# Attention prologue and two expert layers: the low parts in one operation, other ticks for rounding, other first loads

**Profile.** One profiled execution on the slowest core, in us unless ns is written; L12 is line 12 of the kernel. 1 busy time (PEld: TensorE's weight loads), 2 busy tenths in 40 slices (PEclk: granted clock), 3 DMA queues, 4 the chain that ended last, 5 costly groups with the idle time before them and its releaser, 6 DMA issues.

```text
span 1110.0 us, 18336 instructions
## 1 busy us (share of the span) xinstructions
PE 1082.8 (98%) x5912; PEld 959.8 (86%) x5912; DVE 723.2 (65%) x1781; ACT 776.6 (70%) x1370; POOL 676.3 (61%) x831
## 2 busy tenths in 40 slices
PE   6997999999999999999999999999999999999998
PEld 4876998999988888888888888888888888899998
DVE  5995877878486878673767776755566766333332
ACT  5886887988586878783868777765666766455543
POOL 3556776777666666665566666664655554466564
PEclk9998999999999999999999999999999999999999
DMA  4223444344534443345343343344343222344442
GB/s 132 67 65 101 140 144 127 117 146 135 161 113 128 122 120 111 109 119 149 95 132 110 111 122 111 115 139 114 109 119 100 83 76 76 106 141 123 125 131 87
DMA packets 76847, 128.61 MB, mean 116 GB/s; under 512 B 8656, under 2 KB 26064, under 8 KB 76752
## 3 DMA queue, kind: packets, MB, share of 16 engines
q1 hardware_dynamic: 76320, 127.04, 39.6%
q10 hardware_dynamic: 432, 0.39, 0.2%
HBM read 122.68 MB, written 4.72 MB: 115 GB/s over the span
## 4 chain that ended last, share of the span: by engine, by line
PE 88%; DVE 6%; ACT 3%; issue 2%; DMA 1%; POOL 0%; ACTq 0%; DVEq 0%; POOLq 0%
PE bank L810 23%; PE bank L812 23%; PE bank L811 23%; PE scores L780 7%; PE turned L792 5%; PE pv L804 3%; PE pv L805 3%; DVE top L614 2%; PE turned L790 1%; DVE prob L627 1%; ACT prob L493 1%; DVE p_lo L644 1%; PE pv L802 1%; DMA tau_in<-tau 1%; DVE p_hi L649 0%
## 5 line engine op out<-in xcount | busy, mean ns | idle before, releaser
L410 POOL TENSOR_TENSOR w_lo<-w_raw,w_hi 128x512 fp32r<-128x512 f32 x320 | 413.9, 1300 | 173.3 <-ACT w_hi L487 168.9
L487 ACT ACTIVATE w_hi<-w_raw 128x512 fp32r<-128x512 f32 x320 | 199.6, 624 | 63.6 <-PE bank L812 63.5
L810 PE MATMUL bank<-x_hi,w_hi 128*128 128x512 f32 (+1 forms) x640 | 241.1, 377 | 1.8 <-DVE g_lo L683 1.2
L810 PE MATMUL bank<-g_hi,w_hi 128*128 128x512 f32 (+1 forms) x640 | 238.1, 372 | 1.1 <-DVE g_lo L683 1.0
L812 PE MATMUL bank<-x_hi,w_lo 128*128 128x512 f32 (+1 forms) x640 | 236.9, 370 | 0.0
L811 PE MATMUL bank<-x_lo,w_hi 128*128 128x512 f32 (+1 forms) x640 | 236.8, 370 | 0.0
L812 PE MATMUL bank<-g_hi,w_lo 128*128 128x512 f32 (+1 forms) x640 | 235.8, 368 | 0.0
L811 PE MATMUL bank<-g_lo,w_hi 128*128 128x512 f32 (+1 forms) x640 | 235.6, 368 | 0.0
L493 ACT ACTIVATE prob<-scores,edge 128x576 f32<-128x576 f32 x132 | 98.1, 743 | 118.9 <-DVE edge L620 118.5
L614 DVE TENSOR_REDUCE top<-scores 128x1 f32<-128x576 f32 x132 | 99.9, 757 | 92.9 <-PE scores L780 92.2
L509 ACT ACTIVATE p_hi<-turned 128x640 fp32r<-128x640 f32 x144 | 101.4, 704 | 55.7 <-PE turned L792 55.1
(11 more groups left out here) (69 smaller groups left out, 1685.7 us busy)
## 6 DMA issues: line engine op xcount, KB each, us to landing
w_raw<-weights SPq DMA_DIRECT2D x320, 256.0 KB, 2.7
k_raw<-k_in SPq DMA_DIRECT2D x64, 288.0 KB, 2.8
v_raw<-v_in SPq DMA_DIRECT2D x64, 160.0 KB, 2.6
yT<-y_out SPq DMA_DIRECT2D x12, 256.0 KB, 3.2
q_raw<-q_in SPq DMA_DIRECT2D x14, 192.0 KB, 2.9
q_raw<-q_in SPq DMA_DIRECT2D x16, 160.0 KB, 2.9
q_raw<-q_in SPq DMA_DIRECT2D x16, 128.0 KB, 2.8
q_raw<-q_in SPq DMA_DIRECT2D x16, 96.0 KB, 2.7
```

What stands on the lines that cost most here:

```text
L410: nc.gpsimd.tensor_tensor(w_lo[:, slot], w_raw[:, slot], f32(w_hi[:, slot]), ALU.subtract).then_inc(w_lo_ready, 1)
L487: nc.scalar.activation(w_hi[:, slot], w_raw[:, slot], ACT.Copy).then_inc(w_hi_ready, 1)
L810: nc.tensor.matmul(out, w_hi[:, slot, i], moving_hi, start=first, stop=False)
```

**Timings so far.**

| | before |
|---|---|
| median of 3 runs | 1110.7 us (1110.43 to 1111.66) |
| profiled execution | 1111.76 us, span 1110.0 us, mean granted clock 0.997 |
| TensorE busy | 1082.8 us, 98% |
| VectorE busy | 723.2 us, 65% |
| ScalarE busy | 776.6 us, 70% |
| GpSimd busy | 676.3 us, 61% |
| chain that ended last | PE 88%, DVE 6%, ACT 3%, issue 2%, DMA 1% |

**Reference program.**

```python
scores = scale * np.matmul(q, k.transpose(0, 1, 3, 2))
thresh = np.max(scores, axis=-1, keepdims=True) - tau
scores = np.where(scores >= thresh, scores, -1000000000.0)
scores = scores - np.max(scores, axis=-1, keepdims=True)
attn = np.exp(scores)
attn = attn / (np.sum(attn, axis=-1, keepdims=True) + 1e-09)
x = np.matmul(attn, v)                    # heads side by side: 2304 x 512
...
h = x @ w_in                              # 512 -> 2048
g = h * np.clip(h + 3.0, 0.0, 6.0) / 6.0
x = g @ w_out                             # 2048 -> 512
...
h = x @ w_in                              # second pair, own weights
r = np.maximum(h, 0.0)
y = (r * r) @ w_out
```

**Patch.** In the prologue one subtraction of 640 columns writes all low parts of a tile into p_lo, which has one chunk more; before, 512 columns went to p_lo and the low part of the last 64 keys to the lower rows of p_hi. The product with v has a pair of products on 64 rows for these keys in block 0, in place of one on 128 rows. The high parts of q and k are calls of their own, with ticks of their own. The first two heads are rounded ahead of the tick loop, v of those heads one tick later. The first q load goes out on SyncE ahead of k, and ScalarE no longer waits for tau at its start; lag is computed behind VectorE's part of the first head. ScalarE's, VectorE's and GpSimd's lists have another order, TensorE's eight keep_busy products stand behind the transposes and the product with v, the third early start of a unit comes one tick later, and the tiles of a block are spread over 58 slots.

```diff
 TICKS = LEAD + len(BLOCKS) * SLOTS + 1
-START_TICKS = [HEAD_TILES + ahead for ahead in (1, 2, 3)]
-BUSY_SLOTS = 56
+START_TICKS = [HEAD_TILES + ahead for ahead in (1, 2, 4)]
+BUSY_SLOTS = 58
 
...
         count = sum(JOBS[tile.job].block == block for tile in TILES)
-        rooms = [room(slot, block) for slot in range(56)]
+        rooms = [room(slot, block) for slot in range(58)]
         place = 0
...
         CHUNK.append(max(ADD[final] + (0 if n == 0 else 1), LEAD + (n - 1) * SLOTS + 25 if n else 0))
+SPLIT_Q = [-1 if h < 2 else SCORE[FINAL_TILE[h - 2]] + choose(FINAL_TILE[h-2], 2, 0) for h in range(HEADS)]
+SPLIT_K = [-1 if h < 2 else SCORE[FINAL_TILE[h - 2]] + choose(FINAL_TILE[h-2], 1, 0) for h in range(HEADS)]
 SPLIT_QK = [0 if h < 2 else SCORE[FINAL_TILE[h - 2]] + choose(FINAL_TILE[h-2], 1, 0) for h in range(HEADS)]
-SPLIT_V = [0 if h < 2 else VALUE[h - 2] + choose(FINAL_TILE[h-2], 1, 0) for h in range(HEADS)]
+SPLIT_V = [1 if h < 2 else VALUE[h - 2] + choose(FINAL_TILE[h-2], 2, 1) for h in range(HEADS)]
 
...
 UPPER_AT, CORR_AT = at_ticks(UPPER), at_ticks(CORR)
+SPLIT_Q_AT, SPLIT_K_AT = at_ticks(SPLIT_Q), at_ticks(SPLIT_K)
 SPLIT_QK_AT, SPLIT_V_AT = at_ticks(SPLIT_QK), at_ticks(SPLIT_V)
...
         p_hi = sb("p_hi", [P, 2, FULL + 1, SPAN], F32R)
-        p_lo = sb("p_lo", [P, 2, FULL, SPAN], F32R)
+        p_lo = sb("p_lo", [P, 2, FULL + 1, SPAN], F32R)
         corr = sb("corr", [P, SPAN])
...
         consts = sem("consts")
+        half_ready = sem("half_ready")
+        lag_ready = sem("lag_ready")
         ident_zero = sem("ident_zero")
...
 
+            sp.dma_start(q_raw[0][:, 0:JOBS[0].length], q_in[0, :, 0:JOBS[0].length]).then_inc(q_loaded[0], 16)
             load_qk(0)
...
                         empty_rows(p)
-                    for h in SPLIT_QK_AT[tick]:
-                        lower_qk(h)
                     if tick == LEAD - 6:
...
                             lower_unit(unit)
+                    for h in SPLIT_QK_AT[tick]:
+                        lower_qk(h)
                     for chunk in CHUNK_AT[tick]:
...
         def _(act):
-            def upper_qk(h):
+            def upper_q(h):
                 job, x = JOBS[h // 2], h % 2
...
                                      ACT.Copy).then_inc(q_hi_ready, 1)
+
+            def upper_k(h):
+                x = h % 2
+                if h >= 2:
+                    act.wait_ge(scores_ready, FINAL_TILE[h - 2] + 1)
                 act.wait_ge(k_loaded[x], 16 * (h // 2) + 16)
...
 
+            act.dma_start(q_raw[1][:, 0:JOBS[0].length], q_in[1, :, 0:JOBS[0].length]).then_inc(q_loaded[1], 16)
+            act.dma_start(tau_in[:], tau.partition_broadcast(P)).then_inc(tau_loaded, 16)
+            act.wait_ge(half_ready, 1)
+            nc.scalar.activation(act_t[:, 0, 0:1], half_col[:], ACT.Exp)
             for h in range(2):
-                act.dma_start(q_raw[h][:, 0:JOBS[0].length], q_in[h, :, 0:JOBS[0].length]).then_inc(q_loaded[h], 16)
-                if h == 0:
-                    act.dma_start(tau_in[:], tau.partition_broadcast(P)).then_inc(tau_loaded, 16)
-            act.wait_ge(consts, 6)
-            nc.scalar.activation(act_t[:, 0, 0:1], half_col[:], ACT.Exp)
+                upper_q(h)
+                upper_k(h)
+
             for tick in range(TICKS):
                 if tick < LEAD:
+                    if tick == LEAD - 6:
+                        for unit in range(3):
+                            upper_unit(unit)
                     for h in CORR_AT[tick]:
...
                         upper_prob(t)
-                    for h in SPLIT_QK_AT[tick]:
-                        upper_qk(h)
-                    if tick == LEAD - 6:
-                        for unit in range(3):
-                            upper_unit(unit)
                     for t in EXP_AT[tick]:
                         exponent(t)
+                    for h in SPLIT_V_AT[tick]:
+                        upper_v(h)
+                    for h in SPLIT_Q_AT[tick]:
+                        upper_q(h)
+                    for h in SPLIT_K_AT[tick]:
+                        upper_k(h)
                     for chunk in CHUNK_AT[tick]:
...
                         normalise(t)
-                    for h in SPLIT_V_AT[tick]:
-                        upper_v(h)
                 else:
...
                         gate(before[0], before[1], before[2])
-                    for t in EXP_AT[tick]:
-                        exponent(t)
                     for chunk in CHUNK_AT[tick]:
                         upper_x(chunk)
+                    for h in SPLIT_K_AT[tick]:
+                        upper_k(h)
                     for h in CORR_AT[tick]:
...
                         normalise(t)
-                    for h in SPLIT_QK_AT[tick]:
-                        upper_qk(h)
-                    for h in SPLIT_V_AT[tick]:
-                        upper_v(h)
+                    for t in EXP_AT[tick]:
+                        exponent(t)
                     now = slot_of(tick)
...
                         upper_unit(now[0] + 3)
+                    for h in SPLIT_V_AT[tick]:
+                        upper_v(h)
                     before = slot_of(tick - 1)
...
                         upper_g(before[0], before[1], before[3])
+                    for h in SPLIT_Q_AT[tick]:
+                        upper_q(h)
                     for t in UPPER_AT[tick]:
...
             nc.vector.memset(q_st[1][:, 0:REM].bitcast(F32), 0.0).then_inc(consts, 1)
-            nc.vector.memset(half_col[:], 0.5).then_inc(consts, 1)
+            nc.vector.memset(half_col[:], 0.5).then_inc(half_ready, 1)
             nc.vector.memset(x2_hi[:, 0].bitcast(F32), 0.5).then_inc(consts, 1)
             nc.vector.memset(turned[REM:P, 0:P], 0.0).then_inc(consts, 1)
-            dve.wait_ge(tau_loaded, 16)
-            nc.vector.tensor_scalar(lag[:], tau_in[:], 1.0 / SCALE, None, ALU.mult).then_inc(consts, 1)
-            dve.wait_ge(consts, 6)
 
...
                 dve.wait_ge(top_ready, t + 1)
+                if t == 0:
+                    dve.wait_ge(lag_ready, 1)
                 nc.vector.tensor_scalar(edge[:, i, 1:2], top[:, i:i + 1], lag[:], None, ALU.subtract)
...
                 dve.wait_ge(p_hi_ready, t + 1)
-                nc.vector.tensor_tensor(parts_of(t, p_lo, slice(0, FULL)), turned_as(t, slice(P, P + FULL * P)),
+                if t < HEAD_TILES:
+                    nc.vector.tensor_tensor(parts_of(t, p_lo, slice(0, FULL + 1)), turned_as(t, slice(0, P + FULL * P)),
+                                            f32(parts_of(t, p_hi, slice(0, FULL + 1))),
+                                            ALU.subtract).then_inc(p_lo_ready, 1)
+                    return
+                nc.vector.tensor_tensor(parts_of(t, p_lo, slice(1, FULL + 1)), turned_as(t, slice(P, P + FULL * P)),
                                         f32(parts_of(t, p_hi, slice(1, FULL + 1))), ALU.subtract)
...
             first_head()
+            dve.wait_ge(tau_loaded, 16)
+            nc.vector.tensor_scalar(lag[:], tau_in[:], 1.0 / SCALE, None, ALU.mult).then_inc(lag_ready, 1)
 
...
                         share(t)
+                    for chunk in CHUNK_AT[tick]:
+                        if chunk >= PAIRS - 1:
+                            lower_x(chunk)
                     for t in LOWER_AT[tick]:
...
                         mask(t)
-                    for chunk in CHUNK_AT[tick]:
-                        if chunk >= PAIRS - 1:
-                            lower_x(chunk)
                 else:
...
                     pe.wait_ge(x_raw_ready, h)
-                nc.tensor.matmul(pv[:, size], v_st[:, x, FULL], p_hi[:, x, 0, size], start=True, stop=False)
+                if job.block == 0:
+                    for part in (p_hi, p_lo):
+                        nc.tensor.matmul(pv[:, size], v_st[0:REM, x, FULL], part[0:REM, x, 0, size],
+                                         start=(part is p_hi), stop=False)
+                else:
+                    nc.tensor.matmul(pv[:, size], v_st[:, x, FULL], p_hi[:, x, 0, size], start=True, stop=False)
                 for j in range(FULL):
                     nc.tensor.matmul(pv[:, size], v_st[:, x, j], p_hi[:, x, j + 1, size], start=False, stop=False)
-                    last = nc.tensor.matmul(pv[:, size], v_st[:, x, j], p_lo[:, x, j, size], start=False,
+                    last = nc.tensor.matmul(pv[:, size], v_st[:, x, j], p_lo[:, x, j + 1, size], start=False,
                                             stop=(j == FULL - 1))
...
             pe.wait_ge(ident_ready, 1)
-            pe.wait_ge(consts, 6)
+            pe.wait_ge(consts, 4)
             def keep_busy(count):
...
                         score_tile(t)
-                    if 0 < tick < START_TICKS[0] and not VALUE_AT[tick]:
-                        keep_busy(3)
                     for t in TURN_AT[tick]:
                         turn(t)
-                    for h in VALUE_AT[tick]:
```

(5 more changed lines are left out.)

**Effect.** Change in run time: -0.9%.

The changed kernel took 1100.95 us (median of 4 runs, 1100.78 to 1101.04) beside 1110.79 us before: 9.84 us less, a ratio of 0.991 with a 95% interval of 0.9893 to 0.9927. The profiled execution took 1101.04 us, with a span of 1099.2 us and a mean granted clock of 1.00.

A forecast was written before the change was run, and what follows sets the result against it. TensorE was taken to bound the expert layers and VectorE to pace the prologue, with the others close; 1.7 + 2.8 + 1.5 = 6 us off gave 1104.7 us, between 1100 and 1109.3.

The forecast's parts named there:

- the sum of 6 us: Whole kernel: 1.7 us at the start, 2.8 in the prologue and 1.5 at the handover to the expert layers.
- The start: First scores, at 9.0 us: without the load of tau ahead they start 1.5 to 2 us earlier; counted as 1.7 us.
- The prologue: One low-part subtraction of 640 columns saves 0.12 to 0.2 us on each of 24 tiles; counted as 2.8 us.
- The small additional product: Prologue, TensorE: one more small product for each head runs where TensorE has filler; no cost counted.
- VectorE's 92% as the pace: Prologue: VectorE, busy 57.3 of 62 us, sets the pace; TensorE at 57.9 and ScalarE at 54.9 are close.
- The handover: Start of expert layers, 108 to 110 us: later third start and moved q close part of TensorE's gaps; 1.5 us, least certain.
- the clock of 0.50: TensorE's clock at the handover, 108 to 110 us, seen in one profile row; no separate gain counted.
- The risk: Expert ticks: exponents behind normalisation make masked scores 0.1 us late for 120 tiles, costing 12 us, 1117 us; slower 0.08.

**Why the prediction was right, and which of its terms were not.**

The forecast was 1104.7 us, between 1100 and 1109.3, and faster; measured were 1100.95 us. The side was right, and the sum of 6 us was too small: 9.8 us were won. They are waits that became shorter: about 2.0 us at the start, 3.7 us in the prologue by the order of the lists, and 4 us or more at and behind the handover, where the spacing of the tiles, with 2.1 to 2.7 us, is the largest single part of all. The terms of the forecast fared differently, and that the time fell into the range is in part luck.

**The start: right in size.** The forecast gave 1.7 us to the wait for tau, which stood ahead of everything at the start. The first scores started at 7.01 us in place of 9.01. With the wait put back the first scores were at 9.06 us again and the kernel took 1102.99 us, 2.0 us more; each later product was 1.9 to 2.0 us later in that run, up to the end. That run does not price the wait alone: a load of ScalarE's table, 1.28 us, stood behind the wait there, and had run ahead of it in the kernel before. Without it the scores would by estimate have been 0.8 us later than in the changed kernel. The rest of the 2.0 us can lie in when tau lands: at 7.27 us in the trace before, at 6.47 us in another trace with the same queues, at 6.04 us with the new ones. What the other queues gave is not shown.

**The prologue: the amount nearly right, the reason wrong.** The forecast gave it 2.8 us, from 0.12 to 0.2 us a tile for one subtraction in place of two, because VectorE seemed to set the pace. The prologue gave 3.7 us, and beside the new orders the subtraction hardly any of it, so that the term came near is luck. One operation of 640 columns took 816 ns where two had taken 684 and 272: 140 ns saved a tile, as forecast. But with two operations in its place the kernel took only 0.4 us more, and with the old low parts and the old single product as well, 0.2 us more. The small additional product that the one operation needs was put down as free, because TensorE had filler (products without a use for the result); it was not, since the ticks with that product have no filler, the filler of the others runs regardless, and TensorE was busy for all of 30 to 75 us. What one engine saved the other spent. Whether the subtraction alone would have gained more under the old orders was not tried.

The Trainium skill, in its page "Perfetto Trace Analysis", section "Optimizing Scalar/DVE Operations", gives VectorE some 125 ns of overhead per operation on PSUM, and says that larger operations "can improve throughput if the engine is saturated". The 140 ns are near the first. The second names the condition that failed: in the changed kernel VectorE was busy for 41.1 of 45 us, TensorE for 45.0.

What did bring the prologue forward was order. With ScalarE's order of before in the prologue (q and k of a head rounded together ahead of an exponent) the kernel took 1102.66 us, 1.7 us more, and VectorE waited 4.6 us for exponents. With three of TensorE's eight filler products ahead of the transposes again it took 1102.44 us, 1.5 us more. Counted from their first scores, the first expert product came 1.75 and 1.5 us later in these two runs, and 0.3 us later with the two operations: nearly all of the 3.7 us. Reading VectorE's 92% as the pace was the failed step; the same row had TensorE at 57.9 us, above VectorE's 57.3. Before the change no engine was busy throughout, and the waits went round (TensorE for low parts, VectorE for exponents, ScalarE for maxima). By these runs the waits became shorter through the order of the lists, and not through a shorter operation.

**The handover: the largest gain, three times the size forecast, and by another cause.** The forecast gave 1.5 us, to a later third early start of a unit and to q moved behind other rounding. The stretch from the first expert product to the end gave 4 to 5 us. The third early start had no part in it: it stands directly behind the last product with v in both traces, because its call moved ahead of that product in the list when its tick became one later. The main cause is one that the forecast did not price at all, the spreading of a block's tiles over 58 slots in place of 56. With 56 slots put back the changed kernel took 1103.67 us, 2.7 us more; the kernel before with 58 slots alone took 1108.13 us, 2.1 us less than beside it. It moves the second tile of the next block by one tick, so that the rest of the next unit stands ahead of its scores: TensorE waited 1.43 us for masked scores there in place of 1.98, 0.65 us in place of 1.24 for the first g, and no longer 0.83 us before a transpose.

Before, a stretch of 3.4 us at half clock came with each of the first two of these waits; after, there was none. It is tempting to price them at half of 6.8 us, and the runs speak against it. Three executions of the kernel before had a mean clock of 1.00 and took 1109.70 to 1110.20 us, hardly less than its medians of 1110.20 to 1110.79; with 58 slots alone, always at 1.00, it took 1108.13 us. So the spacing's gain is there without any slow stretch. The forecast saw the clock of 0.50 in one row and gave it no price of its own; that did little harm. What it had wrong is what would shorten the waits.

The Trainium skill says in "Perfetto Trace Analysis", section "Matmul Optimizations", that the matmul engine scales its power with use, and that products should run back to back. The trace agrees in that its clock fell at idle waits: the slow stretches began at 100.8 and 107.7 us, and TensorE's waits ended at 100.56 and 107.78 us.

The rest of this stretch came later, in the first block of the expert layers. There the kernel before with 58 slots lost another 1.9 us on the changed kernel, and the changed kernel with ScalarE's old order in the expert ticks 1.3 us.

**The risk did not come.** The way to be slower was to be the exponents, now behind the normalisation in the expert ticks. With ScalarE's old order there the changed kernel took 1102.20 us: the new order is 1.25 us better, and three of that run's four executions, at a mean clock of 1.00, were 1.0 to 1.4 us slower as well. In the kernel before ScalarE had stood idle for 3.18 us ahead of one exponent at the handover.

**The sum.** Taken back one at a time, the spacing cost 2.7 us, the wait for tau 2.0, ScalarE's order in the prologue 1.7, the filler's place 1.5, ScalarE's order in the expert ticks 1.25, and the low parts 0.2: 9.35 of 9.84 us. That the sum nearly closes does not prove that the parts add up: the 2.0 us hold the table's load, and the 2.7 us some of the clock. The rounding of the first v one tick later and GpSimd's order were not tried alone.

**What to carry to other kernels.**

Where three engines are each 89 to 94% busy, as in the prologue before the change, shortening an operation on one of them at the price of work on another moved nothing here; look for in-order lists in which an engine stands at a wait while ready work stands behind it. Filler is work like any other once its engine sets the pace, so an additional product is not free because it stands beside filler. At a handover between stages, count what the next engine can do before its first wait: spreading the tiles a little wider, so that one of them came a tick later there, gave 2.1 to 2.7 us. Before pricing a slow stretch of the clock from one trace, compare executions that have it with executions that do not.

**What the runs showed of the hardware.**

An idle wait of TensorE of the same length was followed by a slow stretch in some traces and not in others. Eight traces have a wait of 1.43 to 1.45 us at the handover, with nearly the same instructions of TensorE around it. In two of them, that with the low parts in two operations and that with ScalarE's old order in the expert ticks, 3.4 us at 1.2 GHz followed; in the other six, the changed kernel's own among them, the clock stayed at 2.4 GHz. A wait of 1.97 or 1.98 us was followed by a slow stretch in both traces that have one; but of the same two kernels one execution in four, and three in 27, had a mean clock of 1.00.

A slow stretch cost much less than half its length where idle waits came behind it. With the low parts in two operations it made the products behind it 0.8 us later, and 0.3 us of that was left once two later waits of the changed kernel (0.65 and 0.31 us) had been used up by it. Two executions of that run with a mean clock of 0.998 took 1101.37 and 1101.54 us, two with 1.00 took 1101.25 and 1101.32.
